# New places for the opening of every engine's instruction order in a fused top-k attention and two-MLP kernel

**Profiler page.** How to read it: one execution, slowest core, us unless ns; L and a number is a source line. 1 busy time by engine, 2 the same in 40 slices (tenths; PEclk the granted TensorE clock), 3 DMA queues, 4 the chain that set the end, 5 groups by cost and what they waited for, 6 DMA issues and landing times.

```text
span 1087.9 us, 24157 instructions
## 1 busy us (share of the span) xinstructions
PE 1052.7 (97%) x7880; PEld 978.6 (90%) x7880; DVE 921.3 (85%) x2035; ACT 772.0 (71%) x1896; POOL 628.8 (58%) x803
## 2 busy tenths in 40 slices
PE   6999889999999999999999999999999999999998
PEld 3555788999999999999999999999999999999997
DVE  4999999888999999999999999999999999982111
ACT  5787988677776777787767777777677777764321
POOL 5776999765655555666555556765555445543211
PEclk9999999999999999999999999999999999999999
DMA  9988799879974997699859976998589648863962
GB/s 355 384 310 291 261 387 338 281 274 330 346 279 165 332 334 268 213 361 381 288 174 320 343 276 202 338 390 308 178 297 333 248 152 305 316 229 121 345 232 78
DMA packets 113596, 309.09 MB, mean 284 GB/s; under 512 B 12608, under 2 KB 26944, under 8 KB 113472
## 3 DMA queue, kind: packets, MB, share of 16 engines
q1 hardware_dynamic: 113472, 307.55, 79.6%
HBM read 261.88 MB, written 45.61 MB: 283 GB/s over the span
## 4 chain that ended last, share of the span: by engine, by line
PE 69%; DVE 16%; ACT 6%; issue 5%; POOL 2%; DMA 1%; SPq 0%; ACTq 0%; POOLq 0%; DVEq 0%
PE ps_h L1252 6%; PE ps_h L1254 6%; PE ps_h L1253 6%; DVE top L1037 6%; DVE rest L1039 5%; PE ps_s L1139 5%; PE ps_y L1196 4%; PE ps_t L1154 4%; PE ps_x L1184 4%; PE ps_h L1214 4%; PE ps_h L1216 4%; PE ps_h L1215 4%; PE ps_y L1236 4%; PE ps_y L1238 3%; PE ps_y L1237 3%
## 5 line engine op out<-in xcount | busy, mean ns | idle before, releaser
L1037 DVE MAX8 top<-rest 128x8 f32<-128x576 f32 x432 | 310.6, 748 | 0.0
L864 POOL TENSOR_TENSOR g_lo<-gate,g_hi 128x256 fp32r<-128x256 f32 x216 | 159.4, 739 | 218.8 <-ACT g_hi L1002 218.5
L1039 DVE MATCH_REPLACE8 rest<-top,rest 128x576 f32<-128x576 f32 x288 | 213.3, 743 | 0.4
L1236 PE MATMUL ps_y<-g_hi,wout 128*128 128x256 f32 x576 | 165.6, 287 | 3.9 <-POOL g_lo L864 3.9
L1252 PE MATMUL ps_h<-x_hi,w_hi 128*128 128x256 f32 x576 | 164.8, 286 | 4.1 <-DVE x_lo L1094 4.1
L1214 PE MATMUL ps_h<-x_hi,win 128*128 128x256 f32 x576 | 165.9, 288 | 0.0
L1216 PE MATMUL ps_h<-x_hi,win 128*128 128x256 f32 x576 | 163.1, 283 | 0.0
L1215 PE MATMUL ps_h<-x_lo,win 128*128 128x256 f32 x576 | 162.9, 283 | 0.0
L1254 PE MATMUL ps_h<-x_hi,w_lo 128*128 128x256 f32 x576 | 162.8, 283 | 0.0
L1253 PE MATMUL ps_h<-x_lo,w_hi 128*128 128x256 f32 x576 | 162.6, 282 | 0.0
L1238 PE MATMUL ps_y<-g_hi,wout 128*128 128x256 f32 x576 | 162.5, 282 | 0.0
(11 more groups left out here) (84 smaller groups left out, 2778.2 us busy)
## 6 DMA issues: line engine op xcount, KB each, us to landing
win<-win_split SPq DMA_DIRECT2D x135, 512.0 KB, 6.5
wout<-wout_split SPq DMA_DIRECT2D x135, 512.0 KB, 5.3
wout<-w_dram SPq DMA_DIRECT2D x72, 512.0 KB, 4.8
k_split<-k_dram SPq DMA_DIRECT2D x64, 288.0 KB, 5.1
v_split<-v_dram SPq DMA_DIRECT2D x56, 320.0 KB, 5.7
v_dram<-v_split SPq DMA_DIRECT2D x32, 320.0 KB, 6.5
k_raw<-kT SPq DMA_DIRECT2D x32, 288.0 KB, 6.1
k_dram<-k_split SPq DMA_DIRECT2D x32, 288.0 KB, 6.2
```

Of the source, the lines that this page charges most:

```text
L864: nc.gpsimd.tensor_tensor(g_lo[:, n % NR, :], gate[:, n % NG, :], g_hi[:, n % NR, :].bitcast(F32), ALU.subtract).then_inc(g_split, 1)
L1037: nc.vector.max(best[:, 8 * n:8 * n + 8], sc if step == 0 else left).then_inc(topk_step[t % 2], 1)
L1039: nc.vector.match_replace(left, best[:, 8 * n:8 * n + 8], sc if step == 1 else left, BELOW_ALL).then_inc(topk_step[t % 2], 1)
L1236: nc.tensor.matmul(y, hi, gh, start=(f == 0 and d % 2 == 0), stop=False, skip_group_check=True)
```

**Old kernel.**

| measure | before |
|---|---|
| time, median of three runs | 1090.53 us (1090.19 to 1091.87) |
| profiled execution, time | 1089.72 us |
| profiled execution, span | 1087.9 us |
| TensorE (PE) busy | 1052.7 us, 97% |
| VectorE (DVE) busy | 921.3 us, 85% |
| ScalarE (ACT) busy | 772.0 us, 71% |
| GpSimd (POOL) busy | 628.8 us, 58% |
| DMA queue q1 | 307.55 MB, 79.6% of 16 engines' span |
| granted TensorE clock, mean | 0.998 |

**Task.**

```python
batch, n_heads, seq, head_dim = (4, 8, 576, 64)      # q, k, v, float32

def _attn_ref(q, k, v):
    scores = scale * np.matmul(q, k.transpose(0, 1, 3, 2))
    kth = np.partition(scores, -32, axis=-1)[..., -32:-31]
    scores = np.where(scores >= kth, scores, -1000000000.0)
    scores = scores - np.max(scores, axis=-1, keepdims=True)
    attn = np.exp(scores)
    attn = attn / (np.sum(attn, axis=-1, keepdims=True) + 1e-09)
    return np.matmul(attn, v)

x = attn_out.transpose(0, 2, 1, 3).reshape(2304, 512)
h = x @ w_in                                         # 512 x 2048
x = (h * (1.0 / (1.0 + np.exp(-h)))) @ w_out         # 2048 x 512
out = ((x @ w1) * (x @ w2) @ w3) @ w_out2            # 1024 wide
```

**Change tried.** The table FIRST_PLACES is replaced; nothing else is. The old one lists 220 places for TensorE, 413 for VectorE and 250 to 386 for the others. The new one lists 300, 500, and 320 to 470. On TensorE the old one ends in the MLP of the second unit (14 of its 16 H), and the new one lists that MLP whole, 9 H of the third unit, 59 QK instead of 46, 54 T instead of 41 and 27 PV instead of 20. Sync gets a list for the first two output stores. Every engine does the same operations as before. The first lines below are TensorE's whole table; of VectorE's, some lines of TOP (seven numbers in a row are one tile).

```diff
 FIRST_PLACES = {
     "tensor": {
-        "QK": (0, 2, 6, 8, 10, 12, 14, 20, 23, 28, 30, 37, 40, 43, 46, 51, 54, 59, 62, 67, 72, 76, 78,
-            84, 93, 99, 105, 107, 117, 120, 128, 130, 137, 147, 153, 159, 165, 171, 177, 183, 189, 195,
-            201, 207, 213, 219,),
-        "T": (17, 19, 25, 27, 33, 36, 42, 45, 50, 53, 58, 61, 66, 69, 74, 75, 79, 82, 86, 90, 98, 102,
-            112, 114, 123, 126, 134, 136, 146, 150, 158, 162, 170, 174, 182, 186, 194, 198, 206, 210,
-            218,),
-        "PV": (22, 31, 39, 48, 55, 64, 71, 77, 83, 96, 109, 119, 131, 143, 155, 167, 179, 191, 203,
-            215,),
-        "W34": (1, 3, 4, 5, 7, 9, 11, 13, 15, 16, 18, 21, 24, 26, 29, 32, 34, 35, 38, 41, 44, 47, 49,
-            52, 56, 57, 60, 63, 65, 68, 70, 73,),
-        "H": (80, 81, 85, 88, 91, 94, 97, 100, 103, 108, 110, 116, 118, 122, 124, 129, 175, 178, 180,
-            184, 187, 190, 193, 197, 200, 204, 208, 211, 214, 217,),
-        "Y": (87, 89, 92, 95, 101, 104, 106, 111, 113, 115, 121, 125, 127, 132, 133, 135, 181, 185, 188,
-            192, 196, 199, 202, 205, 209, 212, 216,),
-        "A": (138, 140, 144, 149, 154, 160, 164, 169,),
-        "B": (139, 141, 145, 151, 156, 161, 166, 172,),
-        "O": (142, 148, 152, 157, 163, 168, 173, 176,),
+        "QK": (0, 1, 3, 6, 10, 12, 18, 21, 25, 28, 32, 35, 39, 42, 49, 51, 57, 63, 65, 69, 75, 78,
+            82, 84, 88, 95, 101, 108, 113, 114, 120, 128, 139, 143, 147, 152, 165, 167, 176, 179,
+            185, 188, 194, 205, 210, 215, 220, 225, 232, 237, 248, 251, 261, 264, 269, 277, 286,
+            291, 298,),
+        "W34": (2, 4, 5, 7, 8, 9, 11, 13, 14, 15, 16, 19, 22, 24, 27, 30, 33, 36, 38, 41, 44, 46,
+            47, 50, 53, 55, 58, 60, 62, 67, 70, 72,),
+        "T": (17, 20, 26, 29, 34, 37, 43, 45, 52, 54, 59, 61, 66, 68, 73, 74, 77, 80, 90, 94, 100,
+            104, 112, 115, 123, 126, 133, 136, 145, 149, 159, 162, 170, 175, 184, 189, 196, 200,
+            209, 213, 221, 224, 231, 235, 242, 245, 254, 257, 266, 270, 279, 282, 290, 294,),
+        "PV": (23, 31, 40, 48, 56, 64, 71, 76, 85, 98, 110, 119, 131, 142, 154, 166, 181, 193, 204,
+            218, 229, 240, 252, 263, 275, 287, 299,),
+        "H": (79, 81, 83, 87, 91, 93, 97, 99, 103, 107, 109, 118, 121, 124, 125, 130, 174, 178,
+            180, 183, 187, 191, 195, 198, 201, 203, 207, 211, 214, 217, 222, 226, 272, 274, 276,
+            280, 283, 285, 289, 293, 296,),
+        "Y": (86, 89, 92, 96, 102, 105, 106, 111, 116, 117, 122, 127, 129, 132, 134, 135, 182, 186,
+            190, 192, 197, 199, 202, 206, 208, 212, 216, 219, 223, 227, 228, 230, 278, 281, 284,
+            288, 292, 295, 297,),
+        "A": (137, 140, 146, 151, 156, 160, 164, 171, 233, 236, 241, 246, 250, 256, 260, 267,),
+        "B": (138, 141, 148, 153, 157, 161, 168, 172, 234, 238, 243, 247, 253, 258, 262, 268,),
+        "O": (144, 150, 155, 158, 163, 169, 173, 177, 239, 244, 249, 255, 259, 265, 271, 273,),
     },
 ...
     "vector": {
 ...
-        "TOP": (0, 2, 4, 6, 8, 10, 12, 1, 3, 5, 7, 9, 11, 13, 14, 17, 19, 21, 23, 25, 28, 16, 18, 20,
-            22, 24, 26, 29, 30, 32, 34, 36, 39, 41, 44, 31, 33, 35, 37, 40, 42, 45, 46, 48, 50, 52, 55,
-            57, 60, 47, 49, 51, 53, 56, 58, 61, 62, 64, 66, 68, 70, 72, 76, 63, 65, 67, 69, 71, 73, 77,
-            78, 80, 82, 84, 87, 89, 92, 79, 81, 83, 85, 88, 90, 93, 94, 96, 98, 100, 102, 105, 108, 95,
 ...
-            335, 340, 342, 346, 330, 332, 334, 339, 341, 344, 348, 349, 353, 355, 357, 362, 365, 368,
-            351, 354, 356, 361, 363, 367, 369, 372, 374, 376, 379, 383, 387, 389, 373, 375, 378, 382,
-            385, 388, 391, 393, 395, 398, 400, 405, 408, 411, 394, 397, 399, 404, 406, 410, 412,),
 ...
+        "TOP": (0, 1, 3, 5, 7, 8, 10, 2, 4, 6, 9, 12, 14, 16, 11, 13, 15, 18, 20, 22, 24, 17, 19,
+            21, 23, 26, 29, 31, 25, 27, 32, 34, 36, 38, 40, 33, 35, 37, 39, 45, 47, 49, 41, 44, 46,
+            48, 51, 52, 54, 50, 53, 55, 61, 63, 64, 66, 56, 58, 60, 62, 65, 68, 70, 67, 69, 71, 73,
+            75, 77, 79, 72, 78, 81, 83, 86, 88, 90, 80, 82, 84, 85, 87, 89, 92, 91, 93, 98, 99,
 ...
+            326, 335, 336, 337, 343, 348, 349, 344, 346, 347, 355, 357, 361, 363, 352, 354, 356,
+            359, 362, 367, 368, 364, 369, 370, 371, 380, 381, 382, 375, 376, 378, 383, 386, 387,
+            388, 390, 391, 393, 395, 397, 399, 406, 396, 398, 403, 407, 411, 412, 414, 408, 409,
 ...
+            466, 468, 473, 474, 479, 481, 469, 470, 478, 480, 483, 484, 493, 485, 486, 487, 488,
+            494, 496, 498, 499,),
 ...
```

More of the change, by code:

```diff
@@ L273 @@
+        "DEN": (28, 42, 57, 74, 95, 109, 119, 138, 151, 175, 194, 217, 239, 259, 283, 302, 316,
+            339, 360, 384, 400, 428, 443, 471, 489,),
+        "RDEN": (30, 43, 59, 76, 97, 112, 122, 140, 152, 176, 195, 218, 240, 260, 284, 306, 322,
[7 rows of a table added]
     },
     "scalar": {
-        "SC": (2, 4, 14, 18, 21, 23, 31, 36, 44, 49, 59, 64, 72, 75, 85, 91, 100, 103, 112, 118, 130,
-            133, 149, 155, 176, 188, 199, 202, 224, 231, 244, 250, 262, 277, 286, 294, 303, 312, 323,
-            333, 343, 350, 360, 368, 377,),
@@ L278 @@
-        "MASK": (13, 16, 29, 30, 42, 43, 56, 62, 70, 71, 83, 90, 98, 99, 110, 117, 123, 124, 141, 142,
[8 rows of a table removed]
-        "EXP": (15, 17, 33, 34, 46, 47, 61, 68, 76, 78, 86, 94, 101, 105, 113, 120, 125, 129, 145, 147,
[18 rows of a table removed]
[8 rows of a table added]
+        "MASK": (12, 15, 25, 26, 35, 45, 49, 60, 64, 70, 81, 87, 93, 97, 107, 111, 120, 125, 138,
[3 rows of a table added]
+        "EXP": (19, 20, 32, 33, 46, 47, 55, 63, 76, 79, 86, 94, 95, 100, 117, 118, 123, 131, 150,
[18 rows of a table added]
     },
     "gpsimd": {
-        "QR": (0, 2, 5, 13, 16, 25, 34, 44, 53, 62, 70, 79, 97, 125, 141, 156, 170, 173, 186, 201, 209,
-            220, 240,),
@@ L310 @@
[L310 to L315, removed]
[12 rows of a table removed]
[6 rows of a table added]
+        "SHIFT": (11, 12, 18, 19, 25, 28, 33, 38, 46, 49, 53, 54, 59, 65, 69, 72, 78, 83, 90, 97,
+            102, 109, 115, 127, 130, 143, 153, 157, 164, 165, 179, 181, 190, 192, 200, 202, 210,
+            217, 223, 224, 235, 236, 247, 251, 258, 262, 271, 272, 279, 285, 291, 292, 297, 301,
+            308, 312, 319,),
@@ L328 @@
+        "NORM": (16, 17, 24, 26, 31, 32, 43, 44, 55, 56, 63, 64, 67, 70, 80, 81, 87, 88, 105, 106,
[12 rows of a table added]
     },
     "sync": {
[7 rows of a table removed]
-        "RAW": (7, 9, 8, 10, 20, 25, 28, 36, 41, 47, 50, 53, 58, 60, 64, 68, 73, 78, 85, 87, 91, 94, 98,
-            102, 117, 130, 127, 138, 136, 148, 144, 157,),
-        "WSK": (21, 26, 29, 37, 43, 48, 51, 54, 59, 61, 65, 69, 74, 79, 86, 88, 92, 95, 99, 103, 118,
-            131, 128, 139, 137, 149, 145, 158, 153, 163, 165, 173,),
-        "Q": (3, 12, 14, 22, 31, 35, 44, 63, 72, 83, 93, 100, 108, 119, 147, 161, 171, 183, 188, 199,
-            212, 220, 233, 252,),
@@ L343 @@
-        "K": (11, 13, 23, 27, 34, 42, 52, 70, 80, 89, 97, 106, 114, 121, 135, 168, 142, 180, 174, 195,
-            185, 206, 196, 215, 207, 228, 216, 238, 229, 249, 244,),
-        "WIN": (112, -1, 123, -1, 129, -1, 140, -1, 151, -1, 156, -1, 164, 175, 176, 177, 219, 222, 226,
-            230, 234, 236, 240, 242, 245, 248, 251, 255, 258,),
-        "WOUT": (124, -1, 132, -1, 143, -1, 150, -1, 160, -1, 167, -1, 172, 178, 181, 182, 191, 197,
-            200, 205, 210, 213, 217, 221, 227, 231, 235, 237, 239, 241, 243, 247, 250, 254, 257,),
@@ L349 @@
-        "VS": (116, 134, 154, 169, 184, 189, 194, 203, 209, 218, 232,),
[7 rows of a table added]
+        "RAW": (8, 20, 13, 22, 21, 26, 33, 32, 35, 45, 48, 51, 56, 59, 64, 60, 76, 73, 82, 74, 98,
[4 rows of a table added]
+        "WSK": (28, 34, 31, 36, 37, 49, 44, 53, 57, 68, 77, 71, 78, 84, 83, 86, 96, 100, 105, 125,
[3 rows of a table added]
+        "WIN": (88, -1, 119, -1, 122, -1, 134, -1, 139, -1, 157, -1, 158, 199, 201, 203, 214, 217,
+            218, 225, 234, 235, 236, 237, 249, 250, 252, 253, 259, 277, 279, 280, 282, 297, 299,
+            305, 308, 309, 315, 319, 321, 323, 324, 329,),
@@ L350 @@
+        "WOUT": (102, -1, 127, -1, 132, -1, 146, -1, 149, -1, 161, -1, 166, 168, 177, 180, 182,
+            187, 188, 197, 204, 205, 206, 219, 220, 221, 227, 231, 241, 246, 247, 251, 255, 257,
+            260, 261, 269, 270, 271, 272, 281, 285, 287, 288, 293, 294, 296, 300, 302, 303, 310,
+            316, 317, 318, 322, 325, 326, 327,),
+        "VS": (152, 172, 173, 181, 192, 195, 208, 209, 210, 228, 254, 258, 264, 290, 304, 306,),
+        "OUT": (223, 262,),
     },
```

**Effect.**

| measure | before | after |
|---|---|---|
| time, median | 1090.54 us (1090.19 to 1093.2) | 1087.01 us (1085.1 to 1087.88) |
| profiled execution, span | 1087.9 us | 1085.0 us |
| TensorE (PE) busy | 1052.7 us | 1053.7 us |
| VectorE (DVE) busy | 921.3 us | 927.1 us |
| ScalarE (ACT) busy | 772.0 us | 770.6 us |

What follows compares the result with a forecast made beforehand. The prediction took TensorE's stream, busy 97% of the span, to bound the kernel. Only shorter TensorE waits from 110 to 260 us counted: 1090.5 - 4.5 = 1086.0 us, range 1079.5 to 1093.0.

Steps and rivals of the forecast that it cites:

- The first unit's MLP would start within a microsecond or two of where it did: Up to 110 us: VectorE limits and its top-k work is fixed, so this start moves by at most 1 or 2 us.
- TensorE's waits of 10.1 us for pT and g_lo: From 110 to 260 us: moving producers ahead of less urgent splits takes back about half of these waits, 4.5 us.
- The part of the table behind 260 us: Behind 260 us: TensorE has no idle time to give, 0.43 us in 50, so new places there bring nothing.
- The other side: Single-tile top-k runs stretch VectorE, attention falls behind, TensorE waits 4 us more: 1094.5 us; slower by over 0.2%: 0.25.

Runs made afterwards that it cites:

- the early feed alone: New order only for operations the changed kernel had started by 27 us, old order for all others, against the kernel before: 1093.16 us, ratio 1.0016.

**Why the prediction was right in size and mostly wrong in place.**

The forecast was 1086.0 us; the kernel takes 1087.0 us, faster by 0.3 to 0.5%. Direction and size were right, and most of the reason was not. The forecast put the whole gain on TensorE's waits behind 110 us. The main cause of the measured gain is the opening ahead of 95 us. VectorE, whose top-k work limits that stretch, gets its scores sooner and did 6.1 us more work in the first 27 us, and the new orders of all engines up to 110 us carry that on, so that the first unit's MLP starts on TensorE at 110.8 instead of 115.3 us. The whole change has a ratio to before of 0.995 (0.9937 to 0.9964). With the new order only up to 110 us it was 0.9977 (0.9968 to 0.9987), about half the gain; with the old order up to 114 us and the new one behind it, 0.9995 (0.9983 to 1.0007), no gain that can be told from none; with the old order only up to 27 us and the new one for all else, 1.0011 (1.0002 to 1.002); with the new order only up to 27 us, 1.0016 (1.0008 to 1.0025). So nothing is gained without the new opening, and the places behind it, where the forecast looked, make the other half once it is there. These kernels have a seam between two orders, which can cost something of its own; the two with the old order up to 27 or 114 us show no wait of TensorE over 1.4 us within 25 us behind theirs.

- *The first unit's MLP would start within a microsecond or two of where it did, since VectorE was busy 27.87 of the last 28 us.* This is the step that failed. That VectorE is full from 82 to 110 us, with fixed work, says only that the end of that work moves with its beginning. In the first 27 us it was busy 12.06 us and waited 13.4 us for scores, of which 9.0 us stood ahead of the first tile; after the change it was busy 17.42 us and waited 9.5, of which 9.1 stood ahead of the first tile. The first MLP moved by 4.5 us.
- *TensorE's waits of 10.1 us for pT and g_lo would shrink by about half, 4.5 us.* Two of the three waits did shrink (pT from GpSimd 5.1 to 0.5, g_lo 2.5 to 0.4, VectorE's pT 2.5 to 2.3), but a new one of 2.2 us for GpSimd's q_lo came, and the waits for VectorE's x_raw and gates are 1.5 and 1.1 us. TensorE's idle time from 110 to 260 us fell by 2.2 us (11.9 to 9.7), and its lead over before grew by 1.2 us from 95 to 230 us (3.7 to 4.9). As a step on top of the early start this term was mis-sized: 1.2 us instead of 4.5. What it keeps is more. With the new order only up to 110 us the 3.7 us wait for pT was still there, followed by another 1.03 us and 6.8 us at half clock, and a lead of 4.3 us at 95 us had shrunk to 1.1 at 230.
- *The part of the table behind 260 us brings nothing.* It goes with a loss of 2 us. TensorE's lead over before falls from 4.9 us at 230 us to 2.9 at 400. In the two other kernels with the new places there it falls likewise (1.4 to -0.6 with the old order to 114 us, 0.1 to -2.0 with the old order to 27 us), and in the three that have the new order up to 27 or 110 us only, and the old one there, it stays within 0.1 us. Since it falls by as much from a lead of 0.1 us as from one of 4.9, it isn't that a lead can't be held. From 260 to 400 us TensorE stood idle 1.5 us after and 0.7 before; where the rest went is not shown. The cleanest test of this, the new order up to 230 us and the old one behind, failed by a stall of its own at the seam, so what an order without these places would take is not shown.
- *The other side: single-tile runs of dependent top-k steps would stretch VectorE, and new waits of TensorE, 4 us in all, would give 1094.5 us.* The first half came true. The new list has 98 places where two steps of one tile stand directly behind one another, the old one none, and the second of such a pair started 0.79 us (MAX8 first) or 0.85 us (MATCH_REPLACE8 first) behind the first, where a pair of two tiles takes 0.66 and 0.73. That is some 12 us of VectorE's time in all, an estimate from these medians, 58 of the places lying between 110 and 260 us; its busy time rose from 921.3 to 927.1 us. TensorE's waits for VectorE from 110 to 260 us rose from 3.1 to 5.5 us, and those for GpSimd fell from 7.6 to 4.0, so the time did not turn. (1094.5 us also lay outside the range that was given, up to 1093.0.)

That 4.5 us were forecast and 3.5 measured (2.9 in the traces) is thus largely luck: 3.7 us that weren't in the sum, 1.2 instead of 4.5 that were, and 2.0 lost where nothing was expected.

Why the early feed alone gained nothing could be read from its trace. VectorE's 5.7 us of lead at 27 us were gone at 54 us: 5.4 us of waiting in front of the row sums, which its old list puts ahead of other tiles' top-k, and on TensorE a QK that waited 3.3 us for a copy of scores, with 6.8 us at half clock from the last 1.2 us of this wait on. Putting the sums later gave VectorE 3.4 us of lead at 40 us, and a ratio of 1.001. Which of the other places between 27 and 110 us carry the lead isn't settled; what is shown is that all of them together do.

**What to carry to other kernels.**

In a stretch where one engine is busy nearly all the time, look at when it got its first inputs before you call its work fixed: time in which it stands in front of an empty input at the start can be time of everything behind. Here 6.1 us of work done earlier by VectorE let the first MLP start 4.5 us earlier. A lead is only kept if the fixed orders of all engines fit it; the same early start with the old lists behind it was 0.16% slower than no early start. The two parts of the new order, each alone, gave 0.23% and 0.05% (the second can't be told from none), and together 0.5%. So an order is judged as a whole, and a cut between two good orders can cost more (5.3 us at one seam here) than either of them gains. Two dependent steps of one tile side by side cost VectorE about 0.12 us each time here, a price to set against what the earlier result brings.

**What the runs showed of the hardware.**

TensorE's clock fell to half of full speed (1.2 instead of 2.4 GHz) at waits in the middle of the kernel, and the time at half clock comes on top of the wait, but for what still lies in it. In the kernel before, a wait of 3.68 us for pT ended at 122.7 us and the clock was half from 124.0 us for 3.4 us:

```profile
121.00:124.00 3.00, 1.30 (x11) 1.33 (x12) 2.97 (x9) 3.00 (x8) 2.94 (x3) 1.00 1.00 371
124.00:127.40 3.40, 3.40 (x18) 3.40 (x17) 3.34 (x10) 3.01 (x9) 3.40 (x5) 0.51 0.93 306
```

With the new order up to 110 us the same wait, 3.67 us, was followed by 6.8 us at half. After the whole change the clock was half for 3.4 us from 158.4 us, 0.4 us before the end of a wait of 2.23 us. With the new order up to 27 us it was half for 6.8 us from within a wait of 3.3 us, and at the seam of the kernel with the new order up to 230 us for 3.4 us behind a wait of 3.8 us. In the eight traces together the clock fell thirteen times ahead of the last few microseconds. Seven of the falls stand at waits of 3.3 to 3.8 us, which are all the waits of that length behind the opening. The other six stand at waits of 1.1 to 2.7 us, and these can't be told by their length: the wait of 2.23 us of the changed kernel, with the same 0.67 us of idle time ahead of it, had no fall in the trace of the kernel with the old order up to 114 us:

```profile
162.35 0.50 PE L1293 MATMUL ps_s<-k_split,q_hi 128*128 128x288 f32 x2 [2.23 <-POOL q_lo L949]
158.00:166.00 8.00, 5.10 (x42) 4.75 (x40) 7.81 (x16) 6.74 (x18) 6.86 (x8) 1.00 0.99 329
```

A matmul of 256 columns took 410 ns at half clock instead of 280, and the next one started 210 ns behind it instead of 120. What this is worth in whole executions isn't clear. Of six of the changed kernel, the two at a mean clock of 1.000 took 1085.1 and 1085.4 us and the four at 0.997 or 0.998 took 1086.8 to 1087.9 us; but with the old order up to 27 us the three at 1.000 took 1092.1 to 1092.6 us and the two at 0.993 took 1092.4 us. The Trainium skill, in "TensorE: Matmul & The Clock Gate", Part 1: The HAM clock gate, says that the array has these two clock levels and drops to the lower one when it has been idle. The traces agree on the two levels and on idle time ahead of a fall, with single waits of 1.1 to 3.8 us there.

VectorE's MAX8 and MATCH_REPLACE8 start sooner behind a step of another tile than behind the step of the same tile whose result they need. After the change, a MAX8 and the MATCH_REPLACE8 of the same tile behind it (it begins with its load of values), 0.78 us from start to start; and before, two MAX8 and the next load, 0.66 us each:

```profile
187.24 0.75 DVE L1053 MAX8 top<-rest 128x8 f32<-128x576 f32 x1
188.02 0.09 DVE L1055 MATCH_VALUE_LOAD rest<-top,rest 128x8 f32 x1
```

```profile
179.56 1.41 DVE L1037 MAX8 top<-rest 128x8 f32<-128x576 f32 x2
180.89 0.07 DVE L1039 MATCH_VALUE_LOAD rest<-top,rest 128x8 f32 x1
```
